# The down product of two expert groups as seven block products over weights kept in DRAM

## What was changed

- In the expert phases of groups 1 and 2 (64 units) the down product is also done with seven block products, in transposed form: weights stand still, 384 tokens stream, two halves of 128 output columns per block product. It is 42 matmuls of 384 columns a unit where there were 36 of 512.
- The gates are then applied to h ahead of the split (`gate`), from rows that are sent to all partitions; GpSimd makes the block sums of h (`make_ts*`) and the low parts (`seven_lo`), and VectorE adds seven results of 128x768 a unit to seven accumulators, which GpSimd combines after the phase (`combine`).
- All split parts and block sums of w1 and w2 are made once, in phase 0 (`make_s2` and `split_s2` are new there), written to DRAM (`keep_w1`, `keep_w2`, `keep_s2`), and read back in the two later phases (`load_back_w1`, `load_back_w2`). One set in SBUF for w1 and one for w2 is refilled in pieces, as each comes free.
- The up and down block products are interleaved, three and two at a time, on TensorE. The accumulators of groups 1 and 2 aren't turned back any more.

The core of the diff:

```diff
+    FAST = [p for p, (net, g) in enumerate(PHASES) if net == 0 and g > 0]
+    SEVENS = [sum(PHASE[j] in FAST for j in range(n)) for n in range(U + 1)]
+    SIXES = [n - SEVENS[n] for n in range(U + 1)]
 
     def is_elu(n):
         return PHASES[PHASE[n]][0] == 1
...
+        return [n % 2, 0, 1 - n % 2, 1, n % 2, n % 2][PHASE[n]]
...
+    T_H11, T_H22, T_T1, T_T3, T_T2, T_H12, T_T4 = range(7)
+    W2_PART = [(2, 5), (5, 7), (0, 2)]
+    W2_FREE = [3, 5, 7]
+    W2_PLACE = [(0, 6), (8, 12), (12, 16)]
+    W2_HI_LO = [(1, 4), (0, 3), (2, 5), (8, 10), (9, 11), (12, 14), (13, 15)]
+    W2_BLK = 256
+    HSLOTS = 5
+    G11, G22, G21, G12 = range(1, 5)
+    TS1, TS3, TS2, TS4 = range(1, 5)
...
+            def keep_w1(n):
+                sp.wait_ge(w1_lo_a, n + 1)
+                sp.wait_ge(w1_lo_s, 4 * n + 4)
+                sp.dma_start(kept_w1[n, :, :, :], w1_op[n % 2].rearrange("p v j c f -> p v (j c f)").bitcast(f32))\
+                    .then_inc(w1_kept[n % 2], 16)
+
+            def keep_w2(n):
+                sp.wait_ge(w2_lo_s, 4 * n + 4)
+                sp.dma_start(kept_w2[n, :, :, 0:3 * W2_BLK],
+                             w2_op[:, n % 2, :, :, :].rearrange("p v i d -> p v (i d)")[:, :, 0:3 * W2_BLK].bitcast(f32))\
+                    .then_inc(w2_kept[n % 2], 16)
+
+            def keep_s2(n):
+                sp.wait_ge(s2_hi_s, n + 1)
+                sp.wait_ge(s2_lo_s, n + 1)
+                for v_ in range(2):
+                    sp.dma_start(kept_w2[n, :, v_, 3 * W2_BLK:].rearrange("p (j d) -> p j d", j=4),
+                                 s2_part(1 + v_)).then_inc(s2_kept, 16)
...
+            def load_back_w1(n, j):
+                m, (j0, j1) = n - FIRST[PHASE[n]], W1_PART[j]
+                if first_fast(n):
+                    sp.wait_ge(up_done, 7 * (n - 1))
+                    sp.wait_ge(w1_kept[w1_set(n)], 16 * (U_M // 2))
+                else:
+                    sp.wait_ge(up_done, 7 * (n - 1) + W1_FREE[j])
+                sp.wait_ge(w1_kept[m % 2], 16 * (m // 2 + 1))
+                sp.dma_start(w1_op[w1_set(n)][:, :, j0:j1, :, :].rearrange("p v j c f -> p v (j c f)").bitcast(f32),
+                             kept_w1[m, :, :, j0 * 2 * P:j1 * 2 * P]).then_inc(w1_back[j], 16)
+
+            def load_back_w2(n, j):
+                m, (j0, j1) = n - FIRST[PHASE[n]], W2_PART[j]
+                if first_fast(n):
+                    sp.wait_ge(down_done, GT * (SIXES[n] - (1 if j == 0 else 0)))
+                    sp.wait_ge(w2_kept[0 if j == 0 else 1], 16 * (U_M // 2))
+                else:
+                    sp.wait_ge(seven_done, 7 * (SEVENS[n] - 1) + W2_FREE[j])
+                sp.wait_ge(w2_kept[m % 2], 16 * (m // 2 + 1))
+                sp.wait_ge(s2_kept, 32 * (m + 1))
+                sp.dma_start(w2_blocks(*W2_PLACE[j]).rearrange("p (v d) -> p v d", v=2).bitcast(f32),
+                             kept_w2[m, :, :, j0 * W2_BLK:j1 * W2_BLK]).then_inc(w2_back[j], 16)
...
+            def make_s2(n):
+
+                a11, a12 = w2_raw[:, 1, 0:W2_BLK], w2_raw[:, 0, 0:W2_BLK]
+                a21, a22 = w2_raw[:, 1, W2_BLK:DM], w2_raw[:, 0, W2_BLK:DM]
+                s4, s1, s3, s2 = [s2_part(0)[:, j, :] for j in range(4)]
+                pool.wait_ge(w2_in, 16 * (n + 1))
+                if n == 0:
+                    pool.wait_ge(x_lo, 7)
+                    pool.wait_ge(logit_t, 2)
+                wait(pool, s2_hi_s, n)
+                wait(pool, s2_lo_s, n)
+                pool.tensor_tensor(s1, a21, a22, ALU.add).then_inc(s2_made, 1)
+                pool.tensor_tensor(s3, a11, a21, ALU.subtract).then_inc(s2_made, 1)
+                pool.wait_ge(s2_made, 4 * n + 1)
+                pool.tensor_tensor(s2, s1, a11, ALU.subtract).then_inc(s2_made, 1)
+                pool.wait_ge(s2_made, 4 * n + 3)
+                pool.tensor_tensor(s4, a12, s2, ALU.subtract).then_inc(s2_made, 1)
...
+            def make_ts1(n):
+                b = SEVENS[n]
+                pool.wait_ge(gated, 4 * b + G21)
+                pool.wait_ge(sevens_lo, 7 * b + T_H22 + 1)
+                pool.tensor_tensor(elu[E22][:, :], elu[E21][:, :], elu[E22][:, :], ALU.subtract).then_inc(sevens_t, 1)
...
+            def seven_lo(n, q):
+                hi, lo = seven_op(n, q)
+                pool.wait_ge(sevens_hi, 7 * SEVENS[n] + q + 1)
+                pool.tensor_tensor(lo, seven_raw(q), hi.bitcast(f32), ALU.subtract).then_inc(sevens_lo, 1)
...
+                p1, p6, p7 = kept(K_P1), kept(K_P6), kept(K_P7)
+                p2, p3, p4, p5 = x_blk(p, 0, 1), x_blk(p, 0, 0), x_blk(p, 1, 1), x_blk(p, 1, 0)
+                if j == 0:
+                    pool.wait_ge(seven_out, 7 * SEVENS[LAST[p] + 1])
+                else:
+                    pool.wait_ge(combined, 7 * i + j)
+                dst, a, b, op = [(p6, p1, p6, ALU.add), (p2, p1, p2, ALU.add), (p3, p3, p6, ALU.add),
+                                 (p7, p6, p7, ALU.add), (p3, p3, p5, ALU.add), (p5, p7, p5, ALU.add),
+                                 (p4, p7, p4, ALU.subtract)][j]
+                pool.tensor_tensor(dst, a, b, op).then_inc(combined, 1)
...
+            def fast_step(u):
+                n = u + 1
+                make_ts1(u)
+                make_ts3(u)
+                make_ts2(u)
+                seven_lo(u, T_T1)
+                seven_lo(u, T_T3)
+                seven_lo(u, T_T2)
+                seven_lo(u, T_H12)
+                make_ts4(u)
+                seven_lo(u, T_T4)
...
+            def seven(n, q):
+
+                b = SEVENS[n]
+                pe.wait_ge(sevens_lo, 7 * b + q + 1)
+                wait(pe, seven_out, 7 * b + q - 1)
+                if first_fast(n) and q < 2:
+                    pe.wait_ge(evicted, GT * SIXES[n])
+                if q in (T_H11, T_T3, T_H12):
+                    pe.wait_ge(w2_back[(T_H11, T_T3, T_H12).index(q)], 16 * (b + 1))
+                dst, (hh, hl) = seven_ps(n, q), seven_op(n, q)
+                wh, wl = [w2_blocks(k, k + 1) for k in W2_HI_LO[q]]
+                for m in range(2):
+                    cut = slice(m * P, (m + 1) * P)
+                    pe.matmul(dst[:, m, :], wh[:, cut], hh, start=True, stop=False)
+                    pe.matmul(dst[:, m, :], wh[:, cut], hl, start=False, stop=False)
+                    mm = pe.matmul(dst[:, m, :], wl[:, cut], hh, start=False, stop=True)
+                mm.then_inc(seven_done, 1)
...
+            def fast_step(u):
+
+                n, turned = u + 1, y_tiles(u)
+                p1(n)
+                p6(n)
+                p5(n)
+                seven(u, T_H11)
+                for j in turned[:1]:
+                    turn_back(j)
+                seven(u, T_H22)
+                p2(n)
+                p7(n)
+                seven(u, T_T1)
+                seven(u, T_T3)
+                for j in turned[1:]:
+                    turn_back(j)
+                p4(n)
+                seven(u, T_T2)
+                seven(u, T_H12)
+                p3(n)
+                seven(u, T_T4)
+
+            def last_fast_step(u):
+                n = u + 1
+                p1(n)
+                seven(u, T_H11)
+                p6(n)
+                seven(u, T_H22)
+                p5(n)
+                seven(u, T_T1)
+                seven(u, T_T3)
+                seven(u, T_T2)
+                seven(u, T_H12)
+                seven(u, T_T4)
+                p2(n)
+                p7(n)
+                p4(n)
+                p3(n)
...
+            def split_s2(n):
+                act.wait_ge(s2_made, 4 * n + 4)
+                wait(act, s2_kept, 32 * n)
+                act.activation(s2_part(1).bitcast(f32r), s2_part(0), ACT.Copy).then_inc(s2_hi_s, 1)
...
+            def seven_hi(n, q):
+                b = SEVENS[n]
+                if q in (T_H11, T_H22, T_H12):
+                    act.wait_ge(gated, 4 * b + {T_H11: G11, T_H22: G22, T_H12: G12}[q])
+                else:
+                    act.wait_ge(sevens_t, 4 * b + {T_T1: TS1, T_T3: TS3, T_T2: TS2, T_T4: TS4}[q])
+                wait(act, seven_done, 7 * b + q - HSLOTS + 1)
+                if first_fast(n) and q < HSLOTS:
+                    act.wait_ge(down_done, GT * SIXES[n])
+                    act.wait_ge(evicted, GT * SIXES[n])
+                act.activation(seven_op(n, q)[0], seven_raw(q), ACT.Copy).then_inc(sevens_hi, 1)
...
+            def gate(n, g):
+
+                b, kk = SEVENS[n], {G11: 0, G22: 1, G21: 0, G12: 1}[g]
+                blk = {G11: E11, G22: E22, G21: E21, G12: E12}[g]
+                src = {G11: up_ps(n, W), G22: c22[:, :], G21: c21[:, :], G12: c12[n % 2][:, :]}[g]
+                if g == G11:
+                    dve.wait_ge(up_done, 7 * n + P2 + 1)
+                    wait(dve, sevens_t, 4 * b)
+                else:
+                    dve.wait_ge(c_made, 5 * n + {G22: C22, G21: C21, G12: C12}[g])
```

(178 more changed lines are left out.)

402 lines of the change are left out of this document (289 added, 113 removed).

## What the kernel has to compute

```python
def _moe_ref(x, w_gate, w1, w2):          # E = 8, F = 1024
    ...                                   # P: 8 rounds of row and column scaling of exp(logits)
    for e in range(E):
        h = np.maximum(x @ w1[e], 0.0)
        ye = h @ w2[e]
        out += P[:, e:e + 1] * ye
    return out

def _moe2_ref(x, w_in, w_out):            # F2 = 2048
    h = x @ w_in
    g = np.where(h > 0.0, h, np.exp(np.minimum(h, 0.0)) - 1.0)
    return g @ w_out
```

## Baseline

| | |
|---|---|
| time, median of 3 runs | 2021.32 us (2018.71 to 2021.6) |
| span of the profiled execution | 2018.9 us |
| PE busy | 1999.8 us (99%) |
| DVE busy | 1414.3 us (70%) |
| POOL busy | 1190.8 us (59%) |
| ACT busy | 895.3 us (44%) |
| HBM read / written | 141.05 MB / 4.72 MB |
| granted TensorE clock | 9 tenths or more in all 40 slices |

### Its profile

The page is one execution under the profiler, slowest core; times in us unless marked ns, Lnnn a source line. Parts: engine busy times, 40 slices in busy tenths (PEclk is TensorE's granted clock), DMA queues, the critical chain, the costliest instruction groups (busy, mean ns, idle before and its releaser), DMA issues. The chain is left out here.

```text
span 2018.9 us, 29987 instructions
## 1 busy us (share of the span) xinstructions
PE 1999.8 (99%) x10655; PEld 1809.7 (90%) x10655; DVE 1414.3 (70%) x2466; ACT 895.3 (44%) x1660; POOL 1190.8 (59%) x1610
## 2 busy tenths in 40 slices
PE   8999999999999999999999999999999999999999
PEld 7888999999999999999999998999999999998898
DVE  5777777666667667666666778766666666778876
ACT  5863342333333333333333577433433333477775
POOL 5656665555556566555555567666555555658662
PEclk9999999999999999999999999999999999999999
DMA  8622222122212222221222222321122222222221
GB/s 153 125 67 76 73 70 68 64 73 74 63 63 74 67 69 63 67 80 63 63 74 73 63 63 63 105 73 63 64 75 73 63 64 81 66 63 63 95 73 53
DMA packets 150661, 147.72 MB, mean 73 GB/s; under 512 B 55216, under 2 KB 116912, under 8 KB 150512
## 3 DMA queue, kind: packets, MB, share of 16 engines
q1 hardware_dynamic: 148336, 142.94, 24.1%
q0 software_dynamic: 864, 2.36, 0.5%
q10 hardware_dynamic: 1312, 0.49, 0.1%
HBM read 141.05 MB, written 4.72 MB: 72 GB/s over the span
## 5 line engine op out<-in xcount | busy, mean ns | idle before, releaser
L587 POOL TENSOR_TENSOR w_lo<-w_raw,w_hi 128x256 fp32r<-128x256 f32 x480 | 352.5, 765 | 714.0 <-ACT w_hi L994 714.0
L839 PE MATMUL psum<-w_hi,h_hi 128*128 128x512 f32 x1440 | 562.3, 390 | 1.6 <-DVE acc L1275 0.9
L841 PE MATMUL psum<-w_hi,h_lo 128*128 128x512 f32 x1440 | 561.9, 390 | 0.0
L840 PE MATMUL psum<-w_lo,h_hi 128*128 128x512 f32 x1440 | 560.4, 389 | 0.0
L1279 DVE SCALAR_TENSOR_TENSOR acc<-psum,prob_eps,acc 128x512 f32<-128x512 f32 x516 | 386.2, 750 | 225.2 <-PE psum L841 215.0
L780 PE MATMUL psum<-x_hi_a,w_hi 128*128 128x384 f32 x1296 | 434.8, 335 | 1.1 <-DVE c L1246 0.7
L783 PE MATMUL psum<-x_hi_a,w_lo 128*128 128x384 f32 x1296 | 434.5, 335 | 0.0
L782 PE MATMUL psum<-x_lo_a,w_hi 128*128 128x384 f32 x1296 | 433.6, 335 | 0.0
L580 POOL TENSOR_TENSOR w_lo<-s_tmp,w_hi 128x256 fp32r<-128x256 f32 x480 | 347.6, 753 | 10.1 <-ACT w_hi L989 10.0
L841 PEld LDWEIGHTS psum<-w_hi,h_lo 128*128 128x128 f32 x1440 | 270.3, 188 | 56.2
L839 PEld LDWEIGHTS psum<-w_hi,h_hi 128*128 128x128 f32 x1440 | 270.2, 188 | 51.6 <-issue 1.0
(11 more groups left out here) (125 smaller groups left out, 2817.7 us busy)
## 6 DMA issues: line engine op xcount, KB each, us to landing
w_raw<-in_moe_w_dram SPq DMA_DIRECT2D x192, 512.0 KB, 3.7
w_raw<-in_moe_w_in_dram SPq DMA_DIRECT2D x24, 512.0 KB, 3.4
w_raw<-in_moe_w_out_dram SPq DMA_DIRECT2D x24, 512.0 KB, 3.7
out_dram<-acc SPq DMA_DIRECT2D x2, 1536.0 KB, 6.1
raw_l_q<-in_q_dram SPq DMA_DIRECT2D x8, 288.0 KB, 6.5
v_l<-in_v_dram POOLq DMA_DIRECT2D x18, 128.0 KB, 4.2
raw_s_q<-in_q_dram SPq DMA_DIRECT2D x16, 144.0 KB
raw_s_k<-in_k_dram SPq DMA_DIRECT2D x16, 144.0 KB
```

The source lines that it names most:

```text
L587: pool.tensor_tensor(w2_lo[n % 2][piece], w2_raw[piece], w2_hi[n % 2][piece].bitcast(f32), ALU.subtract).then_inc(w2_lo_s, 1)
L839: pe.matmul(dst, h_hi[:, i, kk, js], w2_hi[s][:, i, :], start=(i == 0), stop=False)
L840: pe.matmul(dst, h_hi[:, i, kk, js], w2_lo[s][:, i, :], start=False, stop=False)
L841: mm = pe.matmul(dst, h_lo[:, i, kk, js], w2_hi[s][:, i, :], start=False, stop=(i == 1))
```

## Forecast, written ahead of the run

TensorE, busy 99%, was taken to bound the kernel: 2021 us less 60 (56 units, 4 transposes) plus 18 (5 small waits, 8 phase changes, 5 phase 0) gives 1979; larger packets make 1975 likeliest, range 1957 to 2005.

## On the chip

New time over old: 1.0962, so slower.

The changed kernel takes 2214.91 us (median of 4 runs, 2209.56 to 2216.73), the kernel before 2020.01 us in the same runs: a ratio of 1.0962, 95% interval 1.0946 to 1.0977. It is slower by 195 us, where 45 us less was forecast.

The account below looks back on a forecast made before the run.

Parts of the forecast that it names:

- nearly full, I add 5 us: Phase 0: queue 14.9 us and GpSimd 11.8 us of a 15.46 us unit, so 5 us added to the kernel.
- The way to the other side: Phase 0 rival: DRAM writes at only 250 GB/s, units 18.0 us, kernel about 2045 us; slower in all 0.11.
- The gain in a unit: Changed units, TensorE: 84 matmuls of 384 columns, 14.58 us for 15.46; 0.88 us less, 56 us in 64 units.
- 5 us of small waits: Changed units: VectorE fits closely and feeds the product after next through only two PSUM pairs; 5 us added.
- 8 for the changes of phase: Phase boundaries: changes of phase and refilling of emptied buffers cost perhaps 2 us each, 8 in all.
- VectorE and GpSimd keep up: Changed units of 14.58 us: GpSimd needs 12.2 us, VectorE 13.0 us; both fit, VectorE closely.
- The read back fits: Changed units: reading back 3.67 MB at 316 GB/s takes 11.6 us of 14.58.
- The transposes that fell out: Turning back of groups 1 and 2: 48 small transposes fall out, 4 us gained by estimate.

Follow-up runs that it names:

- the fastest of the experiments: Against the kernel with sums' write first and x split at unit's end: w1 and x low parts moved behind most evictions in phases' last fast units; 2046.0 us.

## Looking back

### Why the prediction was wrong

The forecast was 1975 us, 45 us faster; the change made the kernel 195 us slower.

**The main cause: a closed loop in phase 0, some 140 of the 195 us.** Phase 0 is the experts of group 0, whose own down product did not change. There the kernel now also makes block sums of w2, splits them, and writes them to DRAM from one staging buffer. Their write was issued last, behind 2.6 MB of other writes, and that whole batch waited for GpSimd's last operation of the unit. ScalarE could not refill the buffer until the write had left; VectorE, GpSimd and the next batch waited in turn. A turn took 19.9 us where TensorE needs 15.5. With nothing changed but the place of that write, ahead of the loads of w2 and the other writes, the kernel took 2075.4 us instead of 2214.9, and phase 0 fell from 645.5 to 510.1 us (494.6 before the change). So the loop was 135 of the 151 us that phase 0 had lost.

**The step that failed: "nearly full, I add 5 us".** The forecast set 14.9 us of transfers and 11.8 us of GpSimd against a unit of 15.46 us and took the loads as fitting. They did fit, once the loop was open: TensorE at 100% with DMA at 85% and GpSimd at about 80%. But shares of busy time say nothing of a chain through one buffer that crosses five parties (the DMA queue, ScalarE, VectorE, GpSimd, SyncE), and the chain was never added up. Phase 0 cost 151 us where 5 were allowed.

**The way to the other side was the wrong one too.** The rival that the forecast held strongest was that writes to DRAM move at 250 GB/s, which no row had shown. With the write of the sums put first, the queue moved 61.17 MB in 85.3% of 200 us in phase 0, 359 GB/s while busy, with more bytes written than read. The time it gave, 2045 us, is below what was measured; by its own terms, 2.5 us more in each of 32 units, it comes to 2050 to 2055 us.

**The gain in a unit was right in kind, large in size.** Forecast was 15.46 to 14.58 us. Units in the middle of the changed phases take 14.8 us, so 0.66 us is gained, not 0.88: matmuls of 384 columns start 0.174 us apart as a rule, as forecast, but some of them 0.185 or 0.25, and the mean is 0.176. That is 42 us over 64 units, not 56.

**The waits in the changed phases and at their ends were mis-sized: 5 us of small waits and 8 for the changes of phase were forecast.** With 14.8 us in all their units, phases 1 and 3 (the experts of groups 1 and 2) would take 474 us each, together 44 us less than before the change (the old units were a little longer than 15.46 us on average). They took 507.7 and 502.5, 63 us more than that, and the two phases of the second network behind them were 25 us longer than before. So 88 us were lost there, and 44 us of gain became 44 us of loss. Of this, 22 us came from the place of one VectorE operation, which the forecast had not counted among VectorE's work: the low part of the next phase's x stood ahead of sums and evictions that free PSUM, and itself waited for ScalarE. With it moved to the end of the unit, and the write put first, the kernel took 2053.2 us. Moving the low parts of w1 and x in the last unit of a phase as well gave 2046.0 us, 7 us less, of which some 3 lie ahead of the first unit and aren't the edit's. Of the 88 us, some 57 are left in that kernel.

**A stand costs more than itself.** Where TensorE stood for 2.6 us and, after six matmuls, for 1.2 us (from 858 us of the changed kernel), matmuls then started 0.32 us apart, not 0.174, and the window of 20 us around it has a granted clock of 0.83: for part of it TensorE was at 1.2 GHz, the lower of its two levels. The Trainium skill, page TensorE: Matmul & The Clock Gate, section "HAM oscillation — how this bites in real kernels", describes such a case: waits for a DMA in each turn of a loop throw the clock back to the lower level, so the work after each starts slow. The trace agrees, with waits for VectorE in place of the DMA. The forecast had no term for it. Over the whole span the mean granted clock was 0.964, and 0.992 in the fastest of the experiments.

**What was right.** By their load, VectorE and GpSimd keep up in a unit of the new kind: 75 and 77% busy, with 951 ns for an eviction of 768 columns (1.14 us was estimated) and 1034 ns for a GpSimd operation of 384 (1.11). What cost time there was VectorE's order. The read back fits as well: the queue was busy 73.5% of the time. The transposes that fell out were put at 4 us: from each to the next matmul, the 72 of the kernel before take 6.4 us in all and the 24 that are left 2.2, so 4.2 us went.

**On queues.** The sums' write had to wait for the bytes ahead of it: issued at 457.6 us, its packets started at 464, behind those of the w1 and w2 parts, and it was gone at 468.3. The Trainium skill, page DMA: Bandwidth & Descriptors, section "Queues, rings and completion order", says that each DMA engine takes the descriptors of a ring in order; the trace agrees.

**What stays open.** At 2046.0 us the kernel is still 26 us slower than the one before. About 15 us are in the first eleven units of phase 0, some 20 in the phases of the second network, and phases 1 and 3 give back 9. Of the 15, 9.4 are in the second unit: VectorE stands 9.6 us there for the new split of the sums, and TensorE 6.6 us for the work behind it, by the trace; no run moved that split. The others were not tried apart, nor was a second staging buffer for the sums.

### What to carry to other kernels

Before a load is called hidden because each engine has time left, follow each buffer once around: who must have left it, what stands ahead of that in its queue, and how long one turn takes beside the unit. In this kernel a write that freed a buffer belonged at the head of its batch (140 us), and work for a later phase behind the operations that free PSUM for the next product (22 us). A gain of a few per cent in TensorE's steady work, here 42 us, can be lost to a few dozen stands at and near the edges of the phases, here 88 us, the more so as the clock fell behind the longer ones.

### What the runs showed of the hardware beyond that

With the write put first, the DMA engines moved 359 GB/s while busy in the phase with mostly writes to DRAM (61.17 MB in 85.3% of 200 us), against 337 GB/s in the phase that reads back (24.75 MB in 73.5% of 100 us) and 316 in the kernel before. So writes weren't slower than reads here; the packets were larger too, about 2.1 KB in the first two and 1.3 KB in the last, and no run shows the two apart.

GpSimd's operations became longer in some places. In the kernel before, the low parts of w1 of 256 columns took 738 ns. With the write put first, from 300 to 500 us:

```profile
L790 POOL TENSOR_TENSOR w_op<-w_raw,w_op 128x256 fp32r<-128x256 f32 x52 | 50.6, 1005 | 26.4 <-ACT w_op L1383 26.4
L783 POOL TENSOR_TENSOR w_op<-s_tmp,w_op 128x256 fp32r<-128x256 f32 x52 | 37.5, 755 | 0.0
```

Between 300 and 600 us, 49 of 76 operations of the first kind took about 745 ns and the others 916 to 1736. Each of these 27 overlaps a VectorE operation on two SBUF operands (L1656, L1659 or L1664), and L1664 was stretched as well: from 1.23 us in the changed kernel to 1.50 on average here. But 22 of the 49 short ones overlap such an operation too, so the overlap alone doesn't decide it. Nor does the DMA traffic alone: L783, under the same traffic, kept 755 ns. The cause stays open.
